# Work fed to VectorE and ScalarE in smaller portions, one addition moved forward, and a wait taken per tile in a fused attention and two-MLP kernel

## What was changed

Tables that say at which (quad, place) a piece of preparation is done are rewritten: the same pieces, in other portions, more of them at place 2 and fewer at place 3. In quad 12 (q == NQ), wide(1, 0) moves ahead of plus(P7), wide(1, 1) ahead of plus(P4), and side(1, 1) ahead of plus(P3). In gate, TensorE waits once per row of tiles for all four low pieces of xr, instead of for one more at each kk.

```diff
         T_AT = {(1, 0): (3,), (2, 0): (4,), (3, 0): (5,), (4, 0): (6,),
-                (8, 3): (3, 4), (9, 1): (5, 6), (14, 1): (3, 4), (14, 2): (5,), (14, 3): (6,)}
+                (9, 1): (3, 4), (9, 2): (5, 6), (14, 1): (3, 4), (14, 2): (5, 6)}
         U_AT = {(1, 1): (0,), (2, 1): (1,), (3, 1): (3,), (4, 1): (4,), (4, 2): (5,), (5, 1): (6,), (5, 2): (2,),
-                (9, 3): (0, 1), (10, 1): (3,), (10, 3): (4, 5), (11, 1): (6,), (11, 3): (2,),
-                (14, 3): (0,), (15, 1): (1, 3), (15, 2): (4,), (15, 3): (5, 6, 2)}
-
-        MIX_AT = {(7, 1): ((0, 0), (1, 0), (2, 0)), (7, 3): ((3, 0), (0, 1), (1, 1)), (8, 1): ((2, 1), (3, 1)),
-                  (13, 1): ((0, 0), (1, 0), (2, 0)), (13, 2): ((3, 0),),
-                  (13, 3): ((0, 1), (1, 1), (2, 1), (3, 1))}
+                (10, 1): (0, 1), (10, 2): (3,), (11, 1): (4, 5), (11, 2): (6, 2),
+                (14, 3): (0,), (15, 1): (1, 3), (15, 2): (4, 5), (15, 3): (6, 2)}
+
+        MIX_AT = {(7, 1): ((0, 0), (1, 0)), (7, 2): ((2, 0), (3, 0)), (8, 1): ((0, 1), (1, 1)), (8, 2): ((2, 1), (3, 1)),
+                  (13, 1): ((0, 0), (1, 0), (2, 0)), (13, 2): ((3, 0), (0, 1), (1, 1)), (13, 3): ((2, 1), (3, 1))}
 
         XR_ORDER = (4, 5, 6, 7, 0, 1, 2, 3)
-        XR_AT = {(8, 3): (4,), (9, 1): (5,), (10, 1): (6, 7), (10, 3): (0,), (11, 1): (1, 2), (11, 3): (3,),
-                 (17, 1): (0, 1), (17, 3): (2, 3), (18, 1): (4, 5), (18, 3): (6, 7)}
-        XR_SPLIT_AT = {(16, 1): (0, 1), (16, 2): (2,), (16, 3): (3,), (17, 3): (0, 1), (18, 1): (2, 3),
-                       (18, 3): (4, 5), (19, 1): (6, 7)}
+        XR_AT = {(8, 1): (4,), (8, 2): (5,), (9, 1): (6,), (9, 2): (7,), (10, 1): (0,), (10, 2): (1,), (11, 1): (2,),
+                 (11, 2): (3,), (17, 1): (0,), (17, 2): (1,), (17, 3): (2,), (18, 1): (3,), (18, 2): (4,), (18, 3): (5,),
+                 (19, 1): (6,), (19, 2): (7,)}
+        XR_SPLIT_AT = {(16, 1): (0,), (16, 2): (1, 2), (16, 3): (3,), (17, 2): (0,), (17, 3): (1,), (18, 1): (2,),
+                       (18, 2): (3,), (18, 3): (4,), (19, 1): (5,), (19, 2): (6,), (19, 3): (7,)}
...
                 plus(P6, u2, Bk, p1)
                 ahead(q, 1)
+                if q == NQ:
+                    wide(1, 0)
                 plus(P7, u3, Bk, p1)
...
                 plus(P5, c22, A, u3)
                 ahead(q, 2)
                 if q == NQ:
-                    wide(1, 0)
+                    wide(1, 1)
                 plus(P4, c21, Bk, p1)
                 low_k(R22, 1, 1, c22)
                 if q < NA - 1:
                     low_w1(q + 1, 1)
+                if q == NQ:
+                    side(1, 1)
                 plus(P3, c12, A, u2)
                 low_k(R21, 1, 0, c21)
                 if q == NQ:
-                    wide(1, 1)
-                    side(1, 1)
                     wide(1, 2)
                     wide(1, 3)
                     side(1, 3)
...
+                    if st % RT == 0:
+                        pe.wait_ge(xrl_done, 8 * b + KT * (st // RT + 1))
                     t = slice(st * P, st * P + P)
                     for kk in range(KT):
-                        if st % RT == 0:
-                            pe.wait_ge(xrl_done, 8 * b + KT * (st // RT) + kk + 1)
                         c = slice(kk % 2 * DM, kk % 2 * DM + DM)
```

## The program it belongs to

```python
def _moe_ref(x, w_tok1, w_tok2, w_ch1, w_ch2):      # hidden widths 256 and 1536
    xt = x.transpose(0, 2, 1)
    h = np.maximum(xt @ w_tok1, 0.0) @ w_tok2
    u = x + h.transpose(0, 2, 1)
    h2 = np.maximum(u @ w_ch1, 0.0) @ w_ch2
    return (u + h2).astype(np.float32)

def _moe2_ref(x, mu_k, mu_r, w_k, w_v, w_r):        # hidden width 1024
    x_prev = np.concatenate([np.zeros((B, 1, D), dtype=np.float32), x[:, :-1, :]], axis=1)
    xk = mu_k * x + (1.0 - mu_k) * x_prev
    xr = mu_r * x + (1.0 - mu_r) * x_prev
    k = np.maximum(xk @ w_k, 0.0)
    v = k * k @ w_v
    r = 1.0 / (1.0 + np.exp(-(xr @ w_r)))
    return (r * v).astype(np.float32)
```

## Baseline

| | before |
|---|---|
| median of 3 runs | 483.12 us |
| profiled execution: time, span | 482.7 us, 481.0 us |
| TensorE busy (matmul) | 458.2 us, 95% |
| VectorE busy | 339.2 us, 71% |
| ScalarE busy | 258.5 us, 54% |
| GpSimd busy | 218.9 us, 46% |
| mean granted TensorE clock | 0.996 |
| share of the chain that ended last | PE 66%, DVE 12%, ACT 10%, issue 6% |

### One profiled run, no edit

How to read it: one execution, slowest core, us unless ns; L and a number is a source line. 1 busy time by engine, 2 the same in 40 slices (tenths; PEclk the granted TensorE clock), 3 DMA queues, 4 the chain that set the end, 5 groups by cost and what they waited for, 6 DMA issues and landing times.

```text
span 481.0 us, 7812 instructions
## 1 busy us (share of the span) xinstructions
PE 458.2 (95%) x2848; PEld 409.9 (85%) x2848; DVE 339.2 (71%) x700; ACT 258.5 (54%) x529; POOL 218.9 (46%) x213
## 2 busy tenths in 40 slices
PE   4889889999999999999999999999999999999997
PEld 3777777788999999999999898998788878878885
DVE  6699998578666665557788889677897862587303
ACT  5799997455433233413443445267667862667410
POOL 6666775351246435652366347532655273143000
PEclk9999999999999999999999999999999999999999
DMA  6999954310211221212121212121211215110003
GB/s 166 266 232 241 208 120 72 131 45 0 72 63 45 88 78 54 77 55 89 44 89 44 89 44 82 50 89 44 89 44 44 89 62 188 58 45 1 1 0 131
DMA packets 45441, 41.20 MB, mean 86 GB/s; under 512 B 20832, under 2 KB 36704, under 8 KB 45408
## 3 DMA queue, kind: packets, MB, share of 16 engines
q1 hardware_dynamic: 45408, 40.78, 30.6%
HBM read 37.62 MB, written 3.15 MB: 85 GB/s over the span
## 4 chain that ended last, share of the span: by engine, by line
PE 66%; DVE 12%; ACT 10%; issue 6%; POOL 3%; DMA 2%; SPq 0%; ACTq 0%; DVEq 0%; POOLq 0%
PE bank L1325 16%; PE bank L1327 15%; PE bank L1326 15%; PE bank L1462 11%; PE bank L1463 6%; ACT e_sb L642 4%; DMA v<-in_v_dram 2%; ACT qbd L622 2%; DVE ucL L1035 1%; DVE ucF L1056 1%; DVE xrL L1110 1%; DVE u L1103 1%; DVE ucF L1090 1%; ACT kt L630 1%; POOL xL L546 1%
## 5 line engine op out<-in xcount | busy, mean ns | idle before, releaser
L1325 PE MATMUL bank<-ucH,w1H 128*128 128x384 f32 x280 | 94.7, 338 | 3.3 <-DVE u L1205 2.4
L1327 PE MATMUL bank<-ucH,w1L 128*128 128x384 f32 x280 | 94.0, 336 | 0.0
L1326 PE MATMUL bank<-ucL,w1H 128*128 128x384 f32 x280 | 93.9, 336 | 0.0
L572 POOL TENSOR_TENSOR w1S<-stg 128x256 f32<-128x256 f32 x20 | 15.7, 783 | 142.4 <-PE bank L1327 142.4
L1325 PEld LDWEIGHTS bank<-ucH,w1H 128*128 128x128 f32 x280 | 52.6, 188 | 10.8 <-DVE u L1205 3.4
L586 POOL TENSOR_TENSOR w2L<-stg,w2H 128x512 fp32r<-128x512 f32 x40 | 60.3, 1527 | 1.6
L786 ACT ACTIVATE rH<-c 128x384 fp32r<-128x384 f32 x36 | 18.9, 526 | 67.5 <-DVE c L1143 67.5
L1326 PEld LDWEIGHTS bank<-ucL,w1H 128*128 128x128 f32 x280 | 52.9, 189 | 2.1
L1327 PEld LDWEIGHTS bank<-ucH,w1L 128*128 128x128 f32 x280 | 52.6, 188 | 0.0
L582 POOL CAST w2H<-stg 128x1024 fp32r<-128x1024 f32 x20 | 24.7, 1236 | 30.3 <-PE bank L1327 25.8
L1326 PE MATMUL bank<-w2L,rH 128*128 128x512 f32 x96 | 37.9, 395 | 0.0
(11 more groups left out here) (147 smaller groups left out, 1174.9 us busy)
## 6 DMA issues: line engine op xcount, KB each, us to landing
stg<-in_moe_w_ch_dram SPq DMA_DIRECT2D x24, 512.0 KB, 3.4
stg<-in_moe_w_k_dram SPq DMA_DIRECT2D x8, 512.0 KB, 3.4
stg<-in_moe_w_v_dram SPq DMA_DIRECT2D x8, 512.0 KB, 3.2
vw<-in_v_dram SPq DMA_DIRECT2D x16, 240.0 KB, 4.8
kn<-in_k_dram SPq DMA_DIRECT2D x8, 384.0 KB, 5.9
qn<-in_q_dram SPq DMA_DIRECT2D x8, 384.0 KB, 7.1
v<-in_v_dram SPq DMA_DIRECT2D x8, 384.0 KB, 5.5
stg<-in_moe_w_tok_dram SPq DMA_DIRECT2D x6, 256.0 KB, 3.8
```

Source lines behind the costliest of these rows:

```text
L1325: pe.matmul(dst, wH, mH, start=start, stop=False, **more)
L1326: pe.matmul(dst, wH, mL, start=False, stop=False, **more)
L1327: return pe.matmul(dst, wL, mH, start=False, stop=stop, **more)
```

## Expected

TensorE was taken to set the time from 180 us on, working almost without a break. The sum was 483.1 - 2.4 + 0.8 + 2.7 + 1.6 + 1.2 = 487.0 us, range 485.0 to 489.0 us.

## Timing with the edit

Slower: a run takes 0.99% more time than it did.

The changed kernel took 487.81 us, median of 6 runs (487.01 to 489.02), against 483.15 us before (482.52 to 483.73, 6 runs). The ratio is 1.0099, with a 95% interval of 1.0079 to 1.0119: slower by 4.7 us. The profiled execution took 486.57 us, with a span of 484.8 us at a mean granted clock of 0.999.

What follows compares the result with a forecast made beforehand.

Steps and rivals of the forecast that it cites:

- The gain: Place 3, at 346 and 427 us: two TensorE waits of 1.2 us for VectorE sums behind bunched mixing work go, winning 2.4 us.
- Quad 12: Additions moved ahead of sums: P4 starts 1.4 us later, the next quad 1.3 us later, 2.7 us together.
- Place 2 of the early quads: Quads 9 and 11: some 2.4 us of work put where about 1.7 us is free, costing 0.8 us each, 1.6 together.
- Place 1: Quads 10 and 11 carry as much work there or more: the 0.9 us isn't won, and 0.8 us is added.
- The gate: gate(0), starting at 387.79 us, now waits for the fourth low piece, which ends at 388.99 us: 1.2 us lost.
- The strongest way to the other side: Quad 12's early sum isn't held, place 2 has room, gate's pieces come earlier: about 480.5 us; chance of faster 0.09.

## Review

### Why the prediction was right

The prediction was 487.0 us in a range of 485.0 to 489.0 us, and the time was 487.81 us. It summed one gain and four losses, all of them stops of TensorE (idle time ahead of a matmul). The gain and three of the losses were there; the fourth loss was not, and that the sum came out so close is partly luck, as told below.

For the names: a quad is one block product, made as seven products P1 to P7. VectorE makes their sums and the low halves of the hidden values that TensorE multiplies next, and at places 1, 2 and 3 of a quad it also prepares operands for later quads. GpSimd adds up blocks of weights. wide and side are additions of the layer before, which quad 12 still has to do. gate(0) is a multiplication behind quad 16 that takes four low pieces from VectorE.

**The main cause.** TensorE sets the time of this stage, and the change adds more stops of TensorE than it takes away: 7.85 us of them in place of 3.96 us, and the time rose by 4.7 us. Three parts of the change were put back one at a time in the changed kernel of 487.81 us. With the additions of quad 12 back it took 485.39 us, with the early quads' tables back 485.95 us, with the old wait in gate 486.21 us, and with all three back, which leaves the later quads' tables alone, 480.04 us. In the traces each took away its own stops and left the others as they were: 2.78 us in quad 12, 1.34 us at the gate, and for the tables 3.05 us, with the 0.9 us of two old stops back. Together that is 6.3 us, and 7.85 - 6.3 = 1.6 us are the stops left in the kernel with all three back. The times are a coarser witness: 2.4 + 1.9 + 1.6 = 5.9 us by the single runs and 7.8 us with all three back. Each of these medians is over four to six executions that lie up to 2.7 us apart, so that a single difference is good to about 1 us (an estimate), and dips of the clock weigh on some of them (below).

**The gain, foreseen at 2.4 us: right, and larger.** In the kernel before, mixing work bunched at place 3 of quads 13 and 17 held up a sum and stopped TensorE twice, 1.19 us each time. With only the later quads' tables changed both stops were gone and the time fell by 3.1 us, from 483.18 us to 480.04 us. The list of waits counts a stop from the modelled end of the last matmul. From start to start the stop that ended at 346.43 us is longer: the matmul ahead of it started at 344.85 us, and the next one 0.23 us later would be usual, so 1.35 us were lost, and 0.1 us more because the first matmul behind the stop was followed after 0.28 us, where 0.18 us is usual. Some 0.25 us per stop beyond the number in the list accounts for 0.5 of the 0.7 us.

**Quad 12, foreseen at 2.7 us: right in sum, the second half only partly for its reason.** The addition wide(1, 0) can't begin before TensorE has finished a chunk that comes behind P5, and it now stands ahead of the P7 sum, which P4 waits for. So VectorE sat idle for 6.6 us, the last 3.1 us of them with that sum ready to be made (an estimate), and TensorE then stopped 1.34 us (foreseen: 1.4). Before quad 13 it stopped 1.44 us (foreseen: 1.3). The prediction had put this one down to the two additions now ahead of the P3 sum, wide(1, 1) and side(1, 1). With wide(1, 0) alone moved in the kernel before, which then took 486.37 us where 483.14 us was usual, 0.83 us of it were there all the same, since the late sums reach VectorE again by way of ScalarE; the other two additions bring the remaining 0.61 us. The prediction also had no term for GpSimd here. In the changed kernel the low part of the next weights took 1.77 us beside GpSimd's weight sums in quad 12, where it took 1.22 us before, so some 0.5 us of this stop are likely GpSimd's; no run here took it away.

**Place 2 of the early quads, foreseen at 0.8 us each for quads 9 and 11: right in place, too small by half.** The prediction set the work that moved to place 2 (2.4 us) against the time free there (1.7 us). The stops were 1.44 and 1.39 us, and 0.22 us behind quad 10, 3.05 us in all where 1.6 were foreseen. Both sizes were about right: the two subtractions and the mix at place 2 of quad 9 run from 269.92 to 272.46 us. What was left out is that the work behind them slides to where GpSimd adds up weights. The timeline of VectorE in the changed kernel, at the end of quad 9:

```profile
269.92 2.02 DVE L1056 TENSOR_TENSOR ucF<-ucF 128x768 f32<-128x768 f32 x2
271.85 0.61 DVE L1103 SCALAR_TENSOR_TENSOR u<-u,mu,sg 128x384 f32<-128x384 f32 x1
...
272.85 1.39 DVE L1025 TENSOR_TENSOR w1L<-w1S,w1H 128x1024 fp32r<-128x1024 f32 x1
274.16 1.08 DVE L1148 SCALAR_TENSOR_TENSOR rL<-c,rH 128x384 fp32r<-128x384 f32 x1
275.16 0.55 DVE L1143 TENSOR_TENSOR c<-bank,u 128x384 f32<-128x384 f32 x1
```

and GpSimd's beside it:

```profile
272.41 0.75 POOL L572 TENSOR_TENSOR w1S<-stg 128x256 f32<-128x256 f32 x1 [7.46 <-PE bank L1329]
273.11 1.72 POOL L573 TENSOR_TENSOR w1S<-stg 128x256 f32<-128x256 f32 x1
274.79 1.04 POOL L575 TENSOR_TENSOR w1S<-w1S,stg 128x256 f32<-128x256 f32 x1
```

The low half (L1148) took 1.08 us beside them; before the change the same instruction of quad 9 took 0.55 us. With GpSimd's sums held back until VectorE had made that low half, it was 0.55 us again, w1L (L1025) 1.21 us, and the two stops fell to 0.73 and 0.49 us. So the moved work accounts for 0.73 of the 0.8 us foreseen behind quad 9 and 0.49 of the 0.8 us behind quad 11, and GpSimd for the other 0.71 and 0.90 us. The time of that kernel, 488.62 us, didn't fall with its stops, which fell by 1.1 us in all: two new stops of 0.40 and 0.31 us turned up, and its profiled execution had the dip of the clock told below, at 1.5 us. The Trainium skill says in "SBUF — State Buffer", section "Who interferes with whom", that a VectorE instruction with two SBUF inputs contends with a GpSimd instruction that reads SBUF. By that rule the trace agrees: L1148 here reads c and rH, both in SBUF, and doubled.

**Place 1, foreseen as 0.8 us more in quads 10 and 11 and nothing won of the old 0.9 us: wrong.** The two stops of 0.65 and 0.25 us for the first low half left the list of waits, and no new one came at place 1. (In quad 9 about 0.1 us of it is still there: the matmul at 266.82 us starts 0.42 us behind the one ahead of it, which takes 0.28 us.) They lay in quads 9 and 11, and by the timelines their cause was place 3 of the quads ahead, 8 and 10: two 768-wide pieces and a mix ran there into the next quad. These are VectorE's lines at the start of quad 9, two of the kernel before and, behind the dots, one of the changed kernel:

```profile
261.19 1.39 DVE L1103 SCALAR_TENSOR_TENSOR u<-u,mu,sg 128x384 f32<-128x384 f32 x1
262.50 0.55 DVE L1143 TENSOR_TENSOR u<-bank,p 128x384 f32<-128x384 f32 x1
...
261.60 0.56 DVE L1143 TENSOR_TENSOR u<-bank,p 128x384 f32<-128x384 f32 x1 [2.41 <-PE bank L1329]
```

Before the change the first sum of the quad stood behind that mix; after it VectorE had been idle for 2.41 us when the sum's product came; at the start of quad 11 it is the same, with 2.42 us. The work at place 1 of quad 9 is of the same size in both and took about as long (4.1 and 4.2 us), but began some 0.6 us earlier, counted from TensorE's start of that quad. In quads 10 and 11 place 1 has more work, as the prediction said, and it fitted in once it began on time. The prediction looked at the amount of work at place 1 and not at when it could begin. This mistake (0.8 + 0.9 us too much) and the one at place 2 (1.5 us too little) nearly cancel, and that is luck: the listed stops grew by 3.9 us, as much as the prediction's sum.

**The gate, foreseen at 1.2 us: right.** Waiting for all four low pieces at once put the start of gate(0) behind the fourth. The stop grew from 0.68 us to 2.02 us, and with the old wait put back alone it was 0.68 us again and the time 486.21 us.

**The strongest way to the other side** was that the early sum isn't held, place 2 has room and the gate's pieces come in time, for 480.5 us. None of the three held. 480.5 us is nearly what is left with all three losses taken out: the kernel with only the later quads' tables changed took 480.04 us. Its sum was about right and its conditions weren't met.

**What stays open.** The median moved by 4.7 us, and the listed stops by 3.9 us; some 0.25 us more go to the one stop more (six in place of five). The executions of the changed kernel fall in two groups, 486.6 to 487.1 us (four, the profiled one among them) and 488.6 to 489.0 us (three), and the median of 487.81 us lies between them. The lower group is 3.4 to 3.9 us above the kernel before, about what the stops give, and the upper one is 1.5 to 2.5 us above the lower. A dip of the clock behind gate(0), told below, costs 1.5 us and fits the distance. But no profile was taken of an execution in the upper group, and the mean granted clock doesn't tell the groups apart: it is 0.995 or 0.996 in the upper three and in two of the lower four (487.01 and 487.06 us). The clock isn't the only thing that differs between executions either: with the old wait in gate back they range from 484.81 to 486.69 us at the same mean clock of 1.00.

### What to carry to other kernels

Look for two things in the rows before spreading work evenly on an engine that another waits for: which of its instructions the critical engine needs next and by when, and how much idle time lies between them; portions are free up to that time, and beyond it they cost their excess and whatever the instructions behind them lose by sliding beside another engine (here 0.73 us of excess became a stop of 1.44 us). Look also at when the stretch begins: work left over from the place before was what made place 1 late, not the work at place 1. An engine that takes its instructions in order should not be given one whose input comes later than that of the one behind it: here a sum that was ready stood some 3.1 us behind an addition of 0.69 us that TensorE didn't yet need, and moving this one addition cost 3.2 us. And a wait taken once for all pieces is as late as the last piece, so that a wait per piece pays where the last piece is still being made: here 1.34 us of stop.

### What the runs showed of the hardware

I hadn't expected the clock to fall. In the kernel with the rest of the change and only the additions of quad 12 put back, TensorE stopped for 2.03 us ahead of gate(0) and started again at 390.40 us, and 1.5 us later its granted clock went from 1.00 to 0.50 (from 2.4 to 1.2 GHz) for about 3.4 us. This is the table of stretches of that kernel: from:to, length, busy us of PE, PEld, DVE, ACT and POOL, PEclk, DMA share, GB/s.

```profile
390.00:391.00 1.00, 0.60 (x3) 0.55 (x4) 1.00 (x3) 1.00 (x4) 0.00 (x0) 1.00 0.71 164
391.00:392.00 1.00, 1.00 (x6) 0.82 (x5) 1.00 (x3) 0.98 (x2) 0.00 (x0) 0.94 0.94 358
392.00:393.00 1.00, 1.00 (x4) 0.81 (x3) 0.59 (x2) 0.62 (x1) 0.39 (x1) 0.50 0.01 2
393.00:394.00 1.00, 1.00 (x4) 0.71 (x4) 0.00 (x0) 0.00 (x0) 0.92 (x2) 0.50 0.00 0
394.00:395.00 1.00, 1.00 (x4) 0.81 (x3) 0.00 (x0) 0.36 (x1) 1.00 (x2) 0.50 0.00 0
395.00:396.00 1.00, 1.00 (x6) 0.77 (x5) 0.66 (x1) 0.23 (x1) 1.00 (x2) 0.85 0.00 0
```

TensorE's busy share stays at 1.00 and the matmuls get longer. In its timeline:

```profile
391.17 0.39 PE L1325 MATMUL bank<-WrH,xrH 128*128 128x512 f32 x1
...
393.12 0.63 PE L1325 MATMUL bank<-WrH,xrH 128*128 128x512 f32 x1
393.55 0.63 PE L1326 MATMUL bank<-WrL,xrH 128*128 128x512 f32 x1
```

One starts every 0.43 us there instead of every 0.23 us. From the start of gate(0) to the end of the span this kernel took 483.6 - 390.4 = 93.2 us, and the changed kernel, whose clock stayed at 1.00, took 484.8 - 393.1 = 91.7 us: the dip costs 1.5 us. With the old wait in gate back it was 91.7 us too, again at 1.00. The kernel with the early tables back and the one with GpSimd held back show the same dip of 3.4 us, which began 0.35 and 0.5 us after TensorE had started again; they took 93.3 us each from the start of gate(0).

Of the four profiled kernels with the 2.0 us stop these three show the dip behind gate(0); of the four where gate(0) was stopped for 0.68 us none shows it there. Two of these four, the kernel before and the one with wide(1, 0) alone moved, have a dip of the same depth and length at 10.8 and 10.0 us, near the start of the program. The unprofiled executions have only their mean granted clock, and a dip of 3.4 us lowers it by some 0.004 (an estimate: 0.5 * 3.4 / 485). It is 0.996 or lower in 17 of 20 executions of the kernels with the 2.0 us stop, in 4 of 14 executions of the three altered kernels without it, and in 2 of 20 of the kernel before. One pair of kernels differs in the wait in gate alone: with the 2.0 us stop it is 0.996 or lower in 5 of 7 executions, without it in 1 of 6. So the dip goes with the stop. That a stop of this length at this point brings it is likely by these counts; what decides in which executions it comes stays open. The Trainium skill says in "TensorE: Matmul & The Clock Gate", section "What's actually happening", that a gate lets TensorE's clock through at 2.4 or at 1.2 GHz by how busy the engine has been. The three traces agree with the two levels: read in quarters of a microsecond around the dip, they show 1.00 or 0.50, and a value between them only where the clock changed.
